# Adding a product's last terms in PSUM onto its first terms, after a copy of the first was taken, and reading an item's gates two items later

## What was changed

The combination of an item is regrouped. P of item k goes to bank 0 or 1 (k mod 2); its first six matmuls are made (`opened`), ACT copies this block as `cross`, and then the 12 matmuls that were Q's are added onto the same block in PSUM (`closed`), for which PE waits for the copy. Between the two, R and D are made (`single`); in the first item they follow. DVE forms `shared` = cross0 + cross1 + D at half width, adds R, subtracts the other half of the closed block, and multiplies by the closed block; `right` is gone. The output products of item k are made in iteration k+2 instead of k+1, and `leave` follows them. `gh` and `gl` of item k are issued at the start of iteration k+1 (`gates_high`, `gates_low`), in front of that iteration's preparations; the preparations stand in front of `gates` in the engines' order, where they stood behind. All weight sums in the items and all column sums are made on DVE instead of POOL (only the sums of the first two blocks stay on POOL), and those for blocks 2 and 3 and for token group 1 are made in the items. The index arithmetic of `tag` moves from ahead of the stage to item 5.

```diff
-        def weights_sum(f):
+        def weights_sum(f, q_):
             x, (a0, a1, a2, b0, b1, b2) = raw_ab(f)
             w = wsum[f % 2]
+            e = {id(dve): vv, id(pool): g}[id(q_)]
...
-            pool.done(g.tensor_tensor(w[:, 0:2, :], two(x, b0, a0, P), two(x, b1, a1, P), ALU.add))
-            pool.done(g.tensor_tensor(w[:, 2:4, :], two(x, a1, b0, P), two(x, b1, a0, P), ALU.subtract))
-            m_ws[f] = pool.done(g.tensor_tensor(w[:, 4, :], two(x, a0, a0, P)[:, 0], two(x, b1, b1, P)[:, 0], ALU.add))
+            q_.done(e.tensor_tensor(w[:, 0:2, :], two(x, b0, a0, P), two(x, b1, a1, P), ALU.add))
+            q_.done(e.tensor_tensor(w[:, 2:4, :], two(x, a1, b0, P), two(x, b1, a0, P), ALU.subtract))
+            m_ws[f] = q_.done(e.tensor_tensor(w[:, 4, :], two(x, a0, a0, P)[:, 0], two(x, b1, b1, P)[:, 0], ALU.add))
...
-        def prepare(f):
+        def prepare(f, q_):
+            weights_sum(f, q_)
             weights_split(f)
             split_o(f)
...
-        columns_sum(0, 4, pool, m_y[KC - 1])
+        columns_sum(0, 3, dve)
+        columns_sum(0, 4, dve, m_y[KC - 1])
         columns_high(0, 2)
-        columns_sum(0, 3, dve)
...
-        for f in range(GF, 2 * GF):
-            weights_sum(f)
-        for k_ in (0, 3, 4):
-            columns_sum(1, k_, pool)
...
             def gates(k):
                 r, t, f = items[k]
                 if t == 0:
                     pe.wait(m_w[f])
-                if k:
-                    pe.wait(m_right[k - 1])
-                product(k, BP[:, 0:HT], [(A22, 0)])
-                product(k, BP[:, HT:TT], [(A11, 1)])
-                if k:
-                    pe.wait(m_cross[k - 1])
-                product(k, BQ[:, 0:HT], [(A2, 2), (A23, 4)])
-                m_q = pe.done(product(k, BQ[:, HT:TT], [(A1, 3), (A13, 5)]))
-                if k:
-                    pe.wait(m_left[k - 1])
-                product(k, BR[:, 0:HT], [(A12, 6), (A13, 8)])
-                product(k, BR[:, HT:TT], [(A21, 7), (A23, 8)])
-                at = k % 2 * HT
-                m_d = pe.done(product(k, BD[:, at:at + HT], [(AD, 9)]))
...
+                def opened():
+                    if k >= 2:
+                        pe.wait(m_prod_g[k - 2])
+                    product(k, p[0], A22, 0, HIGH, start=True)
+                    product(k, p[1], A11, 1, HIGH)
+                    product(k, p[0], A22, 0, LOW)
+                    return pe.done(product(k, p[1], A11, 1, LOW, stop=True))
+
+                def single():
+                    if k:
+                        pe.wait(m_read_r[k - 1])
+                    product(k, q[0], A12, 6, ALL, start=True)
+                    product(k, q[1], A21, 7, ALL)
+                    product(k, q[0], A13, 8, ALL)
+                    product(k, q[1], A23, 8, ALL, stop=True)
+                    return pe.done(product(k, d, AD, 9, ALL, start=True, stop=True))
+
+                def closed():
+                    pe.wait(m_cross[k])
+                    product(k, p[0], A2, 2, ALL, onto=True)
+                    product(k, p[1], A1, 3, ALL, onto=True)
+                    product(k, p[0], A23, 4, ALL, onto=True)
+                    return pe.done(product(k, p[1], A13, 5, ALL, stop=True, onto=True))
...
-                m = dve.done(tt(left[:], halves2(BP[:, 0:TT]), swap, ALU.subtract))
-                m_right[k] = dve.done(tt(right[:], halves2(BP[:, 0:TT]), cross[:], ALU.add))
-                dve.wait(m, m_d)
-                m = dve.done(tt(left[:], halves2(BR[:, 0:TT]), left[:], ALU.add))
-                dve.wait(m)
-                m_left[k] = dve.done(tt(left[:], BD[:, at:at + HT].unsqueeze(1).broadcast_to([P, 2, HT]), left[:], ALU.add))
-                dve.wait(m_left[k], m_right[k])
-                m_prod_g[k] = dve.done(tt(left[:], left[:], right[:], ALU.mult))
+                m_shared[k] = dve.done(tt(shared[:], cross[:, 0], cross[:, 1], ALU.add))
+                dve.wait(m_shared[k], m_d)
+                m = dve.done(tt(shared[:], d, shared[:], ALU.add))
...
+                m_read_r[k] = dve.done(tt(left[:], halves2(BR[:, 0:TT]), shared[:].unsqueeze(1).broadcast_to([P, 2, HT]),
+                                          ALU.add))
+                dve.wait(m_read_r[k], m_q)
+                swap = two(B0[k % 2], HT, 0, HT)
+                m = dve.done(tt(left[:], left[:], swap, ALU.subtract))
                 dve.wait(m)
+                m_prod_g[k] = dve.done(tt(left[:], left[:], halves2(B0[k % 2][:, 0:TT]), ALU.mult))
...
-            COLUMNS = [(), (1, 2), (0, 3), (4,)]
+            COLUMNS = [(), (), (1, 2, 0), (3, 4)]
...
-                COMING[FR * NTT * r - FR + (i + 1 if i else -2)] = [f]
+                COMING[FR * NTT * r - FR + (i + 2 if i else -2)] = [f]
...
             for k in range(LASTI + 1):
-                gates(k)
+                if k:
+                    gates_high(k - 1)
+                    gates_low(k - 1)
                 r, t, f = items[k]
+                for f_ in COMING.get(k, ()):
+                    prepare(f_, dve)
                 if t < NTT - 1 and r == 0:
                     for k_ in COLUMNS[f]:
+                        if k_ in X_SUM:
+                            columns_sum(t + 1, k_, dve)
                         columns_high(t + 1, k_)
                         columns_low(t + 1, k_)
...
+                if k == FR + 1:
+                    tag_rows()
+                gates(k)
...
-                gates_low(k)
...
-                elif k and k != LASTI - 1:
-                    outs(k - 1)
-                    r, t, f = items[k - 1]
+                elif k > 1:
+                    outs(k - 2)
+                    r, t, f = items[k - 2]
                     if f % FR == FR - 1:
                         for s in range(NS):
                             leave(r, t, s)
```

More of the change, by code:

```diff
@@ L1072, in build @@
         wsum = [sb(f"wsum{i}", [P, 5, P], F32, at=ctx) for i in range(2)]
-        left, right, cross = (sb(n_, [P, 2, HT], F32, at=ctx) for n_ in ("left", "right", "cross"))
+        left, cross = (sb(n_, [P, 2, HT], F32, at=ctx) for n_ in ("left", "cross"))
+        shared = sb("shared", [P, HT], F32, at=ctx)
         at_row = sb("at_row", [P, NT])
@@ L1308, in raw_ab @@
             return r[:, f % GF * P:f % GF * P + 1], [k_ * GA + c * GF * P for k_ in range(2) for c in range(KC)]
-        def weights_sum(f):
+        def weights_sum(f, q_):
             x, (a0, a1, a2, b0, b1, b2) = raw_ab(f)
             w = wsum[f % 2]
+            e = {id(dve): vv, id(pool): g}[id(q_)]
             if f % GF == 0:
-                g.wait_ge(s_g[f // GF % NRING], 48 * (f // GF // NRING + 1))
+                e.wait_ge(s_g[f // GF % NRING], 48 * (f // GF // NRING + 1))
             if f >= 2:
-                pool.wait(m_w[f - 2])
-            pool.done(g.tensor_tensor(w[:, 0:2, :], two(x, b0, a0, P), two(x, b1, a1, P), ALU.add))
-            pool.done(g.tensor_tensor(w[:, 2:4, :], two(x, a1, b0, P), two(x, b1, a0, P), ALU.subtract))
-            m_ws[f] = pool.done(g.tensor_tensor(w[:, 4, :], two(x, a0, a0, P)[:, 0], two(x, b1, b1, P)[:, 0], ALU.add))
+                q_.wait(m_w[f - 2])
+            q_.done(e.tensor_tensor(w[:, 0:2, :], two(x, b0, a0, P), two(x, b1, a1, P), ALU.add))
+            q_.done(e.tensor_tensor(w[:, 2:4, :], two(x, a1, b0, P), two(x, b1, a0, P), ALU.subtract))
+            m_ws[f] = q_.done(e.tensor_tensor(w[:, 4, :], two(x, a0, a0, P)[:, 0], two(x, b1, b1, P)[:, 0], ALU.add))
         def weights_split(f):
@@ L1379, in begin_bilinear @@
             for f in range(GF):
-                weights_sum(f)
-                prepare(f)
+                prepare(f, pool)
         trip(E - 2, False)
@@ L1401, in build @@
         columns_low(0, 4)
[L1402 to L1407, removed]
-        dve.wait(m)
-        D_(tt(past[:], at_row[:].unsqueeze(2).broadcast_to([P, NT, E]),
-              edge[:].unsqueeze(1).broadcast_to([P, NT, E]), ALU.is_ge))
@@ L1411, in build @@
[L1411 to L1414, removed]
-        s_tag = sem("s_tag")
-        for f in range(GF, 2 * GF):
-            weights_sum(f)
-        for k_ in (0, 3, 4):
-            columns_sum(1, k_, pool)
-        pool.wait(m_source)
-        g.wait_ge(s_kept, 16)
@@ L1422, in build, with tag_rows @@
[L1422 to L1425, removed]
+        s_tag = sem("s_tag")
+        def tag_rows():
+            kept, fst = total[:, :, 0], total[:, :, 2]
+            dve.wait(m_at)
+            dve.done(vv.tensor_copy(edge[:, 0:E - 1], fst[:, 1:E]))
+            dve.done(tt(edge[:, E - 1:E], fst[:, E - 1:E], kept[:, E - 1:E], ALU.add))
+            dve.done(vv.tensor_scalar(skip[:, 0:E - 1], kept[:, 0:E - 1], -1.0, float(CAP), ALU.mult, ALU.add))
+            m = dve.done(vv.memset(skip[:, E - 1:E], float(2 * E * CAP)))
+            dve.wait(m)
+            D_(tt(past[:], at_row[:].unsqueeze(2).broadcast_to([P, NT, E]),
+                  edge[:].unsqueeze(1).broadcast_to([P, NT, E]), ALU.is_ge))
```

(84 more changed lines are left out.)

## The computation

```python
# x: 1536 tokens x 384, from the experts; w_a, w_b: 384 x 1536; w_out: 1536 x 384
def _moe2_ref(x, w_a, w_b, w_out):
    a = x @ w_a
    b = x @ w_b
    return (a * b @ w_out).astype(np.float32)
```

## Where the time went without the edit

| | before |
|---|---|
| median of 3 runs | 604.92 us (603.53 to 619.81) |
| the profiled execution's own time | 604.26 us |
| span of the trace | 603.0 us |
| PE busy | 536.0 us, 89% |
| PE weight loads (PEld) | 503.7 us, 84% |
| DVE busy | 492.6 us, 82% |
| ACT busy | 308.0 us, 51% |
| POOL busy | 87.9 us, 15% |
| mean granted TensorE clock | 0.963 of full speed |

### Profiler output for the unedited kernel

One profiled execution on the slowest core, in us unless ns is written; L12 is line 12 of the kernel. 1 busy time (PEld: TensorE's weight loads), 2 busy tenths in 40 slices (PEclk: granted clock), 3 DMA queues, 4 the chain that ended last, 5 costly groups with the idle time before them and its releaser, 6 DMA issues.

```text
span 603.0 us, 11499 instructions
## 1 busy us (share of the span) xinstructions
PE 536.0 (89%) x4283; PEld 503.7 (84%) x4284; DVE 492.6 (82%) x1072; ACT 308.0 (51%) x720; POOL 87.9 (15%) x105
## 2 busy tenths in 40 slices
PE   1649996899999899999999958889979999879995
PEld 1327673799999899999999948889979999879995
DVE  5999999888798887777777998887787787878684
ACT  5656574855465677877777823342242324331211
POOL 1000000001211220000000367600130010101022
PEclk9877897999999999999999989998999999999998
DMA  8998033597231265667766484000111000000011
GB/s 329 276 381 286 15 157 101 180 286 183 70 89 42 79 218 194 233 248 248 234 206 213 109 22 138 1 0 1 66 40 54 1 1 1 2 1 26 27 53 52
DMA packets 46326, 73.35 MB, mean 122 GB/s; under 512 B 16520, under 2 KB 38792, under 8 KB 45384
## 3 DMA queue, kind: packets, MB, share of 16 engines
q1 hardware_dynamic: 44360, 67.97, 36.7%
q0 software_dynamic: 1920, 4.75, 2.5%
HBM read 55.76 MB, written 16.97 MB: 121 GB/s over the span
## 4 chain that ended last, share of the span: by engine, by line
PE 51%; DVE 33%; ACT 9%; DMA 3%; issue 3%; POOL 1%; DVEq 0%; ACTq 0%; POOLq 0%
PE psum L1137 11%; PE psum L1193 10%; PE psum L1456 9%; PE psum L1519 6%; DVE region L376 4%; PE psum L912 3%; PE psum L713 3%; PE psum L863 3%; DVE gl L1508 3%; DMA region<-x_rows 3%; DVE left L1499 2%; DVE left L1497 2%; DVE region L381 2%; DVE left L1495 2%; ACT gh L1503 2%
## 5 line engine op out<-in xcount | busy, mean ns | idle before, releaser
L1456 PE MATMUL psum<-xch,wch 128*128 128x256 f32 x396 | 113.7, 287 | 7.9 <-DVE right L1493 6.9
L1456 PE MATMUL psum<-xcl,wch 128*128 128x256 f32 x396 | 113.0, 285 | 2.2 <-DVE xcl L1304 2.2
L1456 PE MATMUL psum<-xch,wcl 128*128 128x256 f32 x396 | 112.9, 285 | 0.0
L1503 ACT ACTIVATE gh<-left 128x512 fp32r<-128x512 f32 x36 | 22.8, 632 | 148.1 <-DVE left L1499 148.1
L1456 PEld LDWEIGHTS psum<-xch,wch 128*128 128x128 f32 x396 | 76.2, 192 | 9.7 <-DVE right L1493 8.7
L1456 PEld LDWEIGHTS psum<-xcl,wch 128*128 128x128 f32 x396 | 76.5, 193 | 3.0 <-DVE xcl L1304 3.0
L1456 PEld LDWEIGHTS psum<-xch,wcl 128*128 128x128 f32 x396 | 76.0, 192 | 0.0
L1519 PE MATMUL psum<-woh,gh 128*128 128x384 f32 x144 | 50.1, 348 | 15.8 <-DVE gl L1508 14.2
L1137 PE MATMUL psum<-xh,w1h 128*128 128x224 f32 x192 | 53.5, 279 | 1.5 <-DVE xl L1017 1.5
L1193 PE MATMUL psum<-hh,w2h 128*128 128x224 f32 x192 | 53.6, 279 | 0.0
L1137 PE MATMUL psum<-xl,w1h 128*128 128x224 f32 x192 | 53.5, 278 | 0.0
(11 more groups left out here) (207 smaller groups left out, 1504.9 us busy)
## 6 DMA issues: line engine op xcount, KB each, us to landing
raw<-w SPq DMA_DIRECT2D x14, 1536.0 KB, 6.7
sorted_x<-region SPq DMA_DIRECT2D x8, 579.0 KB, 14.1
queries<-qk SPq DMA_DIRECT2D x4, 1152.0 KB, 25.9
xrow<-sorted_x SPq DMA_DIRECT2D x7, 579.0 KB, 6.9
region<-x_rows SPq DMA_DIRECT2D x14, 288.0 KB, 3.4
queries<-w SPq DMA_DIRECT2D x2, 1536.0 KB, 15.2
x_rows<-region SPq DMA_DIRECT2D x5, 576.0 KB, 2.8
region<-a SPq DMA_DIRECT2D x2, 1152.0 KB, 9.1
```

The lines of the kernel that those rows point to most:

```text
L1456: m = nc.tensor.matmul(o, (wch, wcl)[i][:, f % NWS, w_, :], (xch, xcl)[j][t][:, x, :], start=n_ == 0, stop=n_ == len(passes) - 1)
L1503: m_g[k] = act.done(ss.activation(gh[k % GB3][:], left[:].rearrange("p i c -> p (i c)"), ACT.Copy))
```

## Forecast, written ahead of the run

PE's matmul work in the last stage was taken as fixed (216 us), so only its waiting could move: 29 us of new waits against 14 and 6 us saved, 2 us lost to clock; about 7 to 11 us slower, 612 us, range 598 to 623.

## On the chip

New time over old: 1.018, so slower.

| | before | after |
|---|---|---|
| median | 604.22 us (602.53 to 619.81, 4 runs) | 614.4 us (614.1 to 616.05, 4 runs) |
| the profiled execution's own time | 604.26 us | 614.1 us |
| span of the trace | 603.0 us | 612.9 us |
| PE busy | 536.0 us | 539.6 us |
| DVE busy | 492.6 us | 480.5 us |

The ratio is 1.018, 95% interval 1.015 to 1.022: the change makes the program 1.8% slower, 10 to 11 us. One of the four runs before, of 619.81 us, stands apart from the others, which lie within 2.4 us, and is left out of the ratio.

What follows compares the result with a forecast made beforehand.

Steps and rivals of the forecast that it cites:

- no change beyond 2% as the likeliest case: Whole program: chance 0.62 of a time within 2%, 0.12 faster by over 2%, 0.26 slower by over 2%.
- nine items of 1.5 us: Items preparing weights: ACT's copy ends near 4 us, so PE waits 1.5 us; ten such items give about 15 us.
- three that split columns of 2 to 3: Items that split columns alternate DVE and ACT, and wait 2 to 3 us each.
- 6 for item 6: Item 6, with weights and columns together and the index arithmetic just ahead of it, waits some 6 us.
- The wait for gl ends: Last stage: output matmuls read gl two items later, ending 14.2 us of PE waits; at most 14 us gained.
- New waits of 29 us: Last stage: all new waits that the change adds inside items, estimated at 29 us in all.
- 6 us saved at the stage's start: Start of the last stage: 6 us saved there, set against the new waits.
- The index arithmetic: Item 5: takes 5.4 us of DVE, as before the change, just ahead of item 6, which waits some 6 us.
- Middle-round emptying, 1.4 us three times: Last stage: middle-round partial sums, now ahead of gh on ACT, cost about 1.4 us three times.
- Clock: 2 us expected: PE's clock: 2 us lost in smaller clock dips.
- 592 us by preparations that overlap: Last stage, strongest way to the other side: preparations overlap the waits better, only four or five short ones stay; 592 us.

## Looking back

### Why the prediction was right, and which of its terms were not

The program went from 604.2 to 614.4 us; 612 us had been predicted, in a range of 598 to 623, with no change beyond 2% as the likeliest case. The mechanism was right: the waits for `gl` go, and a larger wait for a copy behind preparations comes. That the sizes met so closely is in part luck. The forecast's own terms for the new waits (nine items of 1.5 us, three that split columns of 2 to 3, 6 for item 6, 4.2 for the emptying) add to 30 to 33 us, not to its 29, and with the savings and the clock to 12 to 15 us slower, not 7 to 11; and, as shown below, several of them were too large where others were too small.

**Main cause.** The change makes PE wait inside each item for ACT's copy of the first block, and puts all preparations of weights and token columns in front of that copy. PE waited 30.6 us for it in 15 of 36 items, where the waits that the change takes away (14.2 us for `gl`, 6.9 us for `right`) were less. With the copy alone moved in front of the preparations the kernel took 602.6 us; with the splits moved behind the item's whole gate work, every instruction on the same engine, 589.0 us. The regrouping brings the wait in; what stands ahead of the copy in ACT's and DVE's queues makes it long enough to cost the 10 us. Part of what stands there are the weight sums, which the change moved from POOL to DVE: with them back on POOL alone the kernel took 608.4 us. With the copy first as well it took 604.5 us, so this is not a second, separate cost.

**The wait for gl ends: right.** The output matmuls' 14.2 us of waits for the low part of the gates went to zero. But the credit was given to the wrong part. It is not the second item of distance that does it: with the output products one item later the changed kernel took 611.5 us, with no wait for `gl`. And in the kernel before, the distance alone gave 604.8 against 604.5 us, since the waits went over to another result of DVE (from 6.9 to 16.7 us). What ends it in the changed kernel isn't isolated. There `gl` is made ahead of the item's preparations; but with the splits ahead of `gl` again, as in the kernel before, and the output products one item later, the regrouped kernel waited only 0.3 us for `gl` (587.6 us). So neither the distance nor that place is needed by itself, and no run tells which part of the regrouped item ends the wait.

**New waits of 29 us: right in sum (30.6 us), wrong in its parts.** Ten items prepare weights; 1.5 us each was expected of them, and 6 us of item 6. Six of them, two rows of three in succession, waited 0.9 to 1.3 us each. The others waited longer: 5.0 and 3.4 us in the first two items, 5.3 us in item 6 and 3.4 us in item 18. All ten come to 23.7 us. The three items that only split columns were expected to wait 2 to 3 us each; they waited 3.5, 1.2 and 0.8 us, 5.4 in all.

**6 us saved at the stage's start: wrong.** The 5.2 us of waits for `right` there went, but a 5.0 us wait for the copy behind the first preparation took their place. The first item's product was done 14.1 us after the stage's first matmul before, and 15.2 us after it in the changed kernel: nothing was saved there.

**The index arithmetic: mis-sized.** It was read as 5.4 us of DVE just ahead of the full item 6, and blamed for much of that item's wait. In its new place it took 1.5 us, and three items later the kernel was no faster (616.7 us). Item 6 did wait 5.3 us, and 5.2 us with the arithmetic moved away; what stood ahead of its copy were its own preparations, seven instructions on ACT with two waits for DVE's sums among them. The 5.4 us were a duration beside POOL's sums, and did not carry over to a place where POOL is idle.

**Middle-round emptying, 1.4 us three times: about right in sum.** The two plain items behind such an emptying waited 0.6 and 0.9 us for the copy; item 18, which also prepares weights, waited 3.4 us where other preparing items of that kind waited 0.9 to 1.3. By that estimate the emptying cost some 3.7 us (0.6 + 0.9 + 2.2) against 4.2 expected; no run takes it away. Moving the emptying behind `gh` was no cure (616.6 us), since it stayed in front of the next copy.

**Clock: 2 us expected, 3.6 us measured.** PE was busy 539.6 us instead of 536.0 with the same number of matmuls. From 340 to 420 us, where the waits of 5.0, 3.4, 3.5 and 5.3 us lie, the granted clock was 0.87 on the mean, against 0.94 before; over the run it fell from 0.963 to 0.953. Behind the wait of 3.38 us, matmuls started 0.21 us apart until 367.1 us, and 0.12 us apart from there.

**What the prediction missed.** It saw the order on ACT and took it as a cost of about 1.5 us an item. It didn't see the chain on DVE: wait for `gh`, `gl`, sums, splits, the next item's five operations, 7.3 us where PE needs about 6.0. This difference is about what the six items in two rows of three waited, and moving ACT's copy first left it at 7.3 us. Splits behind the gates make it 6.3 us. The prediction's way to a faster result, 592 us by preparations that overlap, was real, but in another order than the change has.

ACT worked in the order issued: in item 6 it sat idle 1.08 and 1.71 us for sums, while the copy issued behind them stood back. The Trainium skill, "PSUM — Partial Sum Buffer", section "Engine vs sequencer instructions", says that the ScalarE, VectorE and GpSimd queues are strict FIFO; the trace agrees.

**Open.** In the order with the splits behind, the kernel before took 602.8 us and the changed one 589.0 us. They differ in the grouping and in where `gh` is issued, and also in how the column splits are spread and where the index arithmetic stands. Two consecutive preparing items took 7.97 us of DVE against 6.31; 1.37 us of the difference lie between the product and the end of the splits, where DVE idled 1.00 us behind `gh`, and 0.28 us in the shorter chain of the regrouping. That speaks for the place of `gh`; a run that changes that alone was not made. How much of the 14 us is the regrouping's isn't known.

### What to carry to other kernels

When a change makes an engine wait for a short copy in the middle of its work, that copy has to be first in its queue: look at what stands ahead of it, item by item. Work for later items goes behind the current item's chain, where it also fills the time in which another engine makes a result. A wait that disappears from the trace is a gain only if the chain behind it gets shorter; if it stays, as with the output products two items later, the same microseconds come back at the next meeting point.

### What the runs showed of the hardware

Several small DVE operations took four to seven times as long while POOL added beside them. The index arithmetic in the timeline of the kernel before (POOL's sums lay at 350.7 to 356.7 us):

```profile
353.17 1.20 DVE L1411 TENSOR_TENSOR past<-past,skip 128x96 f32<-128x96 f32 x1
...
354.69 0.83 DVE L1413 TENSOR_TENSOR gate<-gate,at_row 128x12 f32<-128x12 f32 x1
355.55 1.19 DVE L1414 CAST source<-gate 128x12 int32<-128x12 f32 x1
```

and of the kernel after, with POOL idle:

```profile
393.39 0.26 DVE L1417 TENSOR_TENSOR past<-past,skip 128x96 f32<-128x96 f32 x1
...
393.97 0.17 DVE L1419 TENSOR_TENSOR gate<-gate,at_row 128x12 f32<-128x12 f32 x1
394.17 0.17 DVE L1420 CAST source<-gate 128x12 int32<-128x12 f32 x1
```

1.20 against 0.26 us, 0.83 against 0.17, 1.19 against 0.17: the added time, 0.66 to 1.02 us, is of the length of a POOL addition (0.46 to 1.27 us each there), not a share of the operation's own. The Trainium skill, "SBUF — State Buffer", section "Who interferes with whom", says that a VectorE instruction with two SBUF inputs contends with a GpSimd instruction that reads SBUF, and that the loser of the shared ports blocks for the whole instruction; the first two rows fit that. The third, the cast, has one input, and the sentence on two inputs doesn't cover it.

In the gates the same shows. With the weight sums back on POOL and the copy first, `shared<-cross`, which has both inputs in SBUF, took 0.96 us in the preparing items where it met a POOL sum, against 0.42 us elsewhere; the next operation, with one input in PSUM, took 0.42 us while POOL's next sum (0.93 us, from 443.88 us) ran:

```profile
442.99 0.93 POOL L1320 TENSOR_TENSOR wsum<-raw 128x256 f32<-128x256 f32 x1 [4.99 <-DVE wcl L1017]
...
444.24 0.42 DVE L1521 TENSOR_TENSOR shared<-psum,shared 128x256 f32<-128x256 f32 x1
```

That is 0.54 us given back of the 0.9 us that DVE saves by not making the sums. Moving them to POOL gained 6 us with ACT's copy behind the preparations (608.4 against 614.4 us), and nothing with the copy first (604.5 against 602.6).
